# Replacing a four-engine barrier between attention and token mixing by single waits, with small matrices and first transposes moved ahead of it

### What does this kernel compute?

```python
# 1: attention, for each of 4 x 8 heads
scores = scale * q @ k.T + minimum(bias, 0)       # causal
attn = softmax(scores); y = attn @ v
# 2: mixing of tokens, then of channels
xt = x.transpose(0, 2, 1)
h = xt @ U @ V                                    # U: 576 x 32, V: 32 x 576
u = x + h.transpose(0, 2, 1)
x = u + maximum(u @ w_ch1, 0) @ w_ch2             # 512 -> 2048 -> 512
# 3: attention experts on x, with gate weights, to (4, 576, 512)
```

### What was edited?

The barrier is removed. GpSimd builds the small matrices before it scales the last two pairs, not after. TensorE transposes the first four tiles of batch 0 inside the flush, before the last head's value products, and the fifth behind them; ScalarE and VectorE split those four tiles inside their flush too, ahead of the last head's addition. For that the token buffers are put at other addresses. Single waits take the barrier's place: for the last pair's scaling before batch 3's tokens (and the last tile of batch 2) and before the first weights are split, for the last additions before the first mixed product, and for the last use of a PSUM bank. The mixed products of a batch are spread differently over its tiles.

```diff
-    for i, (dst, offset) in enumerate(((xnhi, late_half[0]), (xnlo, late_half[1]), (xnhi, late_half[2]),
-                                       (xnlo, spare_at))):
+    behind = weights_at + 3 * FT * DM * 4 + 2 * DM * 4
+    for i, (dst, offset) in enumerate(((xnhi, late_half[2]), (xnlo, behind), (xnhi, late_half[0]), (xnlo, late_half[1]))):
...
+        MIXED = ((), (), (0, 1, 2), (3, 4, 5), (6, 7))
...
-        def barrier(e):
-
-            e.drain().then_inc(phase_done, 1)
-            e.wait_ge(phase_done, 4)
...
             bodies(pool, phA, values_a)
-            scale_rows(2 * BODIES_A - 2, 0)
-            scale_rows(2 * BODIES_A - 1, 1)
 
             pool.memset(U3hi[:, :, :].bitcast(F32), 0.0)
...
             pool.tensor_tensor(Vst[low, :], Vn[low, :], Vst[low, :], ALU.subtract).then_inc(m_cut, 1)
-            barrier(pool)
+            pool.wait_ge(m_cut, 1)
+            scale_rows(2 * BODIES_A - 2, 0)
+            scale_rows(2 * BODIES_A - 1, 1)
...
-        def pe_flush(pe, ph):
+        def pe_flush(pe, ph, between=lambda: None):
...
                 pe_pv(pe, ph, d, -2, PV_STEPS[2, LAG])
+            between()
             pe.wait_ge(ph.pt_lo, 20 * d)
             pe_first_queries(pe, ph, d, -1, ptp[0]).then_inc(ph.transposed, 1)
             pe_pv(pe, ph, d, -1, tuple(range(NT)))
...
-            pe_flush(pe, phA)
-            barrier(pe)
...
+            def first_tokens():
+
+                pe.wait_ge(phA.scaled, 2 * BODIES_A - 2)
+                for t in range(NT - 1):
+                    token_tile(0, t)
+
+            pe_flush(pe, phA, first_tokens)
...
+                if n == 0:
+                    pe.wait_ge(phA.o_done, 4 * BODIES_A)
...
-            for t in range(NT):
-                token_tile(0, t)
+            token_tile(0, NT - 1)
             pe.wait_ge(m_cut, 1)
+
+            pe.wait_ge(phA.pt_lo, 20 * BODIES_A + 1)
             for b in range(B):
...
                     if b + 1 < B:
+                        if b + 1 == B - 1 and t == 0 or b + 1 == B - 2 and t == NT - 1:
+                            pe.wait_ge(phA.scaled, 2 * BODIES_A)
                         token_tile(b + 1, t)
...
-                    if b and t:
-                        for n in (2 * t - 2, 2 * t - 1):
+                    if b:
+                        for n in MIXED[t]:
                             mixed((b - 1) * 2 * DT + n)
...
             act_first_queries(act, -1, ptp[0]).then_inc(ph.pt_hi, 1)
+            between()
             act_low_part(act, ph, d, -1)
...
-            act_flush(act, phA)
-            barrier(act)
...
-            tokens(0)
+            act_flush(act, phA, lambda: tokens(0, range(NT - 1)))
+            tokens(0, range(NT - 1, NT))
...
                 if b < 2:
+                    if b == 0:
+
+                        act.wait_ge(phA.scaled, 2 * BODIES_A)
                     weights(b)
...
             dve_first_queries(dve, phA, D_A, -1, ptp[0]).then_inc(phA.pt_lo, 1)
+            for t in range(NT - 1):
+                token_low(0, t)
             dve_add(dve, phA, D_A, -1)
-            barrier(dve)
...
-            for t in range(NT):
-                token_low(0, t)
+            token_low(0, NT - 1)
+
+            dve.wait_ge(phA.o_done, 4 * D_A)
```

More of the change, by code:

```diff
@@ L206, in attention_moe_experts_kernel @@
     xnhi, xnlo = [], []
-    for i, (dst, offset) in enumerate(((xnhi, late_half[0]), (xnlo, late_half[1]), (xnhi, late_half[2]),
-                                       (xnlo, spare_at))):
+    behind = weights_at + 3 * FT * DM * 4 + 2 * DM * 4
+    for i, (dst, offset) in enumerate(((xnhi, late_half[2]), (xnlo, behind), (xnhi, late_half[0]), (xnlo, late_half[1]))):
         place["at"] = offset
         dst.append(sb(f"xn{i}", [P, NT, DM], F32R))
+    assert behind >= phase_a_end and behind + NT * DM * 4 <= late_half[3] and late_half[2] >= attention_end + 2 * 2 * NT * 2 * D * 4
     place["at"] = late_half[3]
@@ L275, in attention_moe_experts_kernel @@
         O = psum("O", [P, 2, 512])
-        phase_done = sem("phase_done")
         burst_set = sem("burst_set")
@@ L1210, in act_step, with act_flush @@
             act_exp(act, ph, c, d, NT * g + i)
-        def act_flush(act, ph):
+        def act_flush(act, ph, between=lambda: None):
             d = ph.bodies
@@ L1258, in _, with tokens @@
             bodies(act, phA, body_a)
-            act_flush(act, phA)
-            barrier(act)
             banks = [slot[0][:, 0, :], slot[0][:, 1, :], slot[1][:, 0, :], slot[1][:, 1, :]]
-            def tokens(b):
-                for t in range(NT):
+            def tokens(b, ts=range(NT)):
+                for t in ts:
                     n = b * NT + t
@@ L1597, in inputs @@
                     last.then_inc(u_lo, 1)
-            for t in range(NT):
+            D_A = phA.bodies
+            for m in range(LAG + 1):
+                dve_pt(dve, phA, D_A, m)
+                if m == LAG - 1:
+                    dve_invert(dve, phA, D_A, 0)
+            dve_factor_rows(dve, phA, D_A, 0, phA.pt_hi, 20 * D_A, ptp[1])
+            dve_add(dve, phA, D_A, -2)
+            dve.wait_ge(phA.pt_hi, 20 * D_A + 1)
+            dve_first_queries(dve, phA, D_A, -1, ptp[0]).then_inc(phA.pt_lo, 1)
+            for t in range(NT - 1):
                 token_low(0, t)
+            dve_add(dve, phA, D_A, -1)
+            token_low(0, NT - 1)
+            dve.wait_ge(phA.o_done, 4 * D_A)
             for b in range(B):
```

### What does the profiler show before the change?

How to read it: one execution, slowest core, us unless ns; L and a number is a source line. 1 busy time by engine, 2 the same in 40 slices (tenths; PEclk the granted TensorE clock), 3 DMA queues, 4 the chain that set the end, 5 groups by cost and what they waited for, 6 DMA issues and landing times.

```text
span 981.0 us, 16793 instructions
## 1 busy us (share of the span) xinstructions
PE 902.3 (92%) x5228; PEld 762.1 (78%) x5228; DVE 498.1 (51%) x1279; ACT 447.2 (46%) x1146; POOL 191.5 (20%) x246
## 2 busy tenths in 40 slices
PE   7899989899959999999999999999989898979896
PEld 4777777777747788888888888888988787969775
DVE  4787888888838634221131122112155676575762
ACT  3787777777835323211020111011145565656662
POOL 3445454444330000000000000000015142150300
PEclk9999999999979999999999999999989898989987
DMA  8655565655301132300000000000001111112111
GB/s 202 150 137 155 133 156 134 153 136 149 82 25 43 49 123 86 87 1 1 1 1 1 0 1 1 1 1 1 1 1 49 35 31 44 50 46 70 43 59 64
DMA packets 94852, 61.31 MB, mean 62 GB/s; under 512 B 68288, under 2 KB 76720, under 8 KB 94800
## 3 DMA queue, kind: packets, MB, share of 16 engines
q1 hardware_dynamic: 93600, 60.33, 23.4%
q10 hardware_dynamic: 1200, 0.30, 0.1%
HBM read 41.53 MB, written 4.92 MB: 47 GB/s over the span
## 4 chain that ended last, share of the span: by engine, by line
PE 83%; issue 7%; DVE 4%; ACT 3%; DMA 2%; POOL 1%; SPq 0%; POOLq 0%; DVEq 0%; ACTq 0%
PE slot L830 11%; PE slot L831 11%; PE slot L832 11%; PE ptp L874 8%; PE ptp L830 7%; PE ptp L832 7%; PE ptp L831 7%; PE O L904 6%; PE slot L854 5%; PE slot L855 4%; PE slot L955 2%; PE ptp L888 1%; PE slot L858 1%; PE slot L996 1%; PE slot L960 1%
## 5 line engine op out<-in xcount | busy, mean ns | idle before, releaser
L1621 DVE SCALAR_TENSOR_TENSOR hlo<-ptp,hhi 128x512 fp32r<-128x512 f32 (+1 forms) x80 | 51.0, 638 | 282.6 <-ACT hhi L1312 282.6
L1312 ACT ACTIVATE hhi<-ptp 128x512 fp32r<-128x512 f32 (+1 forms) x80 | 44.4, 555 | 324.4 <-PE ptp L832 324.4
L1172 ACT ACTIVATE Pb<-biased,row_min 64x576 f32<-64x576 f32 (+4 forms) x240 | 144.8, 603 | 94.3 <-DVE row_min L1420 92.5
L874 PE MATMUL ptp<-identf,Pb 128*128 128x128 f32 (+1 forms) x720 | 115.1, 269 | 43.4 <-issue 41.8
L1431 DVE TENSOR_TENSOR PTlo<-ptp,PThi 128x320 fp32r<-128x320 f32 (+4 forms) x240 | 116.2, 485 | 20.3 <-ACT PThi L1185 16.3
L874 PEld LDWEIGHTS ptp<-identf,Pb 128*128 128x128 f32 (+1 forms) x720 | 72.8, 142 | 64.1 <-issue 58.4
L830 PE MATMUL slot<-hhi,w2hi 128*128 128x512 f32 (+1 forms) x320 | 117.9, 368 | 0.3 <-DVE hlo L1621 0.3
L832 PE MATMUL ptp<-uhi,w1lo 128*128 128x512 f32 (+1 forms) x320 | 117.7, 368 | 0.0
L832 PE MATMUL slot<-hhi,w2lo 128*128 128x512 f32 (+1 forms) x320 | 117.7, 368 | 0.0
L830 PE MATMUL ptp<-uhi,w1hi 128*128 128x512 f32 (+1 forms) x320 | 117.7, 368 | 0.0
L831 PE MATMUL ptp<-ulo,w1hi 128*128 128x512 f32 (+1 forms) x320 | 117.7, 368 | 0.0
(11 more groups left out here) (165 smaller groups left out, 1781.6 us busy)
## 6 DMA issues: line engine op xcount, KB each, us to landing
KX<-QK SPq DMA_DIRECT2D x48, 288.0 KB, 4.0
ncum<-neg_cum SPq DMA_DIRECT2D x32, 288.0 KB, 3.9
norm<-factors SPq DMA_DIRECT2D x48, 144.0 KB, 3.0
qkn<-in_q SPq DMA_DIRECT2D x32, 128.0 KB, 3.1
vn<-in_v SPq DMA_DIRECT2D x32, 128.0 KB, 3.0
w1raw<-in_moe_w_ch SPq DMA_DIRECT2D x16, 256.0 KB, 2.9
w2raw<-in_moe_w_ch SPq DMA_DIRECT2D x16, 256.0 KB, 3.1
out<-osb SPq DMA_DIRECT2D x16, 256.0 KB, 2.0
```

What stands on the lines that cost most here:

```text
L874: last = pe.transpose(ptp[n % 2][:, j * w:(j + 1) * w], Pb[i][0:w, j * P:(j + 1) * P], identf[0:w, 0:w])
L1172: act.activation(Pb[i][0:w, 0:n], biased[0:w, m % 2, 0:n], ACT.Exp, bias=row_min[0:w, m % 10:m % 10 + 1], scale=-1.0, accum_out=row_sum[u] ...
L1621: dve.scalar_tensor_tensor(out=hlo[f % 2][:, 0:n], in0=hidden_bank(c, f), scalar=0.0, in1=hhi[f % 2][:, 0:n], op0=ALU.max, op1=ALU.subtrac ...
```

### What were the times without the change?

| what | value |
|---|---|
| time, median of 3 runs | 979.53 us (979.01 to 980.94) |
| the profiled execution's own time | 983.14 us |
| its span in the trace | 981.0 us |
| TensorE busy | 902.3 us (92%) |
| VectorE, ScalarE, GpSimd busy | 498.1, 447.2, 191.5 us |
| mean granted TensorE clock | 0.965 |
| TensorE busy from 284 to 292 us | 0.00 us |

### Faster or slower?

The edit saved 1.1% of the run time.

The changed kernel takes 969.42 us (968.5 to 970.92, 4 runs) against 979.84 us (979.01 to 980.94, 4 runs) for the kernel before: 10.4 us less, a ratio of 0.9894 (95% interval 0.9877 to 0.9912). The profiled execution took 969.02 us, with a span of 967.0 us. The profiled execution of the kernel before was longer than any of its four timed ones (983.14 us), so spans differ by more, 14.0 us.

The account below looks back on a forecast made before the run. GpSimd's work, barrier and transposes held TensorE for 14.32 us on the chain; less 0.88 and 2.34 or 0.96 us, the gain is 11.1 or 12.5 us. It took 12 us: 967.5 us, between 965.0 and 970.0.

Parts of the forecast that it names:

- the forecast's sum: Between last value product and first mixing product: 14.32 us between two useful TensorE products, all on the chain that ends last.
- The small matrices fit into GpSimd's pause: Before scaling pair 14 GpSimd idles 11.02 us; the matrices with their passes take some 6.6 us, so they fit.
- The barrier and the transposes: Before mixing: barrier goes, pair 15's scaling needed only by fourth batch; sixteen of 24 transposes move ahead, 0.88 us left.
- The clock at the seam: Around the last value products: gain 11.1 us at clock 0.50; 12 us taken, as the clock falls but comes back.
- Its other branch: Clock stays up at the last value products: gain 12.5 us, then value products shorten by about another microsecond.
- The forecast's way to 981 us: Mixing stage: clock stays at half through most, about 13 us of products take twice as long; slower had chance 0.02.
- The new order of the mixed products moves them little: Later mixing stage: it keeps its own waits for VectorE, and the new product order changes them little.

### Why was the prediction right, and what it missed?

The forecast was 967.5 us, in a range of 965.0 to 970.0 us, and the time is 969.42 us. The main cause is the one it named. Between the last value product of the attention and the first product of the mixing stage stood the load of the last pair's normalizing rows, GpSimd's scaling of the last pair, its making of the small matrices, the barrier and 24 transposes, 14.1 us in series in the trace (14.3 us by the forecast's sum). TensorE did nothing before the transposes, and from 284 to 292 us VectorE worked for only 0.42 us and ScalarE not at all. The change takes nearly all of it off the chain: the first mixing product starts at 283.32 us instead of 297.15 us, 13.83 us earlier. The new order of the mixed products, together with a fall of the clock late in the mixing stage, then gives back 5.2 us before the channel network begins.

- **The small matrices fit into GpSimd's pause: right.** They lie from 263.4 to 270.0 us, before the scaling of the pair before the last, which starts at 274.39 us against 274.45 us before. Moved alone, with the barrier kept, they bring the mixing stage 5.1 us nearer and the time to a ratio of 0.9931 (0.9905 to 0.9956). VectorE was not slowed by it: from 263 to 274 us it was busy for 9.10 us in both traces, with GpSimd busy for 0.42 us before and 6.74 us after. The Trainium skill ("SBUF — State Buffer", section "SBUF: two separate sides") says that the two engines share a port pair which one of them holds for a whole instruction, and names VectorE operations with two SBUF inputs, against a GpSimd operation that reads SBUF, among those that ask for it. Most of VectorE's work in that stretch reads one input from PSUM; no run here shows such a block.
- **The barrier and the transposes: right.** The barrier's own cost was about 0.1 us, from the end of GpSimd's last operation at 292.56 us to the first transpose at 292.68 us; it cost time by making the first batch wait for the scaling of the last pair, which only later work needs. Single waits let mixing begin before the last pair is scaled (284.91 us). The forecast had that scaling needed only by the fourth batch; ScalarE's first split of weights waits for it too, but starts only at 289.49 us, when the scaling had long ended. The forecast did not name the load of the last pair's normalizing rows, which held GpSimd's scaling until 284.44 us and went off the chain with it. From the kernel with the small matrices moved alone to the changed one with its tokens behind the value products, mixing comes another 6.0 us nearer, and with the tokens moved ahead a further 2.7 us. 5.1, 6.0 and 2.7 us make the 13.8 us. No run takes the barrier away alone: the middle step also holds the new buffer addresses.
- **The clock at the seam: mis-sized, to the good.** The forecast let it fall to half and come back, and took 12 us off. It stayed at 1.00, where before it was 0.50 from 280 to 282 us: the sixteen moved transposes took 1.80 us, and TensorE's work on the last head behind them took 2.00 instead of 3.60 us, 1.6 us less where the forecast had about one. Its other branch, with the clock up, had 12.5 us and that microsecond, which is close to the measured 13.83 us. The forecast's way to 981 us, a clock at half through most of the mixing stage, did not come either: it stood at 1.00 until about 314 us. With these transposes put back behind the value products it fell to 0.50 again. The Trainium skill ("TensorE: Matmul & The Clock Gate", section "What's actually happening") has the clock follow how busy the array was of late. The traces agree in direction: none of four with the pause filled fell here, three of four with the pause open did.
- **"The new order of the mixed products moves them little": wrong.** This is the step that failed: the forecast put the new order at nothing. The stretch from the first mixing product to the channel network grew from 30.61 to 35.79 us. Three products in a row on two buffers of PSUM, the memory that TensorE writes, make TensorE wait for VectorE's addition before it has sent off the next tile. The period of a batch went from 8.8 to 10.2 us, twice, at a granted clock of 1.00 in both kernels: 2.9 us of the loss stand without any help from the clock, and with the old order put back the period is 8.8 us again. The waits for the additions went from 3.9 to 7.4 us in all. With the old order put back in the changed kernel the waits are 3.9 us and the stretch 30.62 us; with the new order alone in the kernel before, the stretch is 36.02 us and the time 985.39 us against 981.48 us (ratio 1.0034, 1.0003 to 1.0065).
- **The clock late in the mixing stage: not foreseen.** It fell to half at about 314 us, after TensorE had been busy for 1.76 of 4 us, and the first products of the channel network still ran at it. That costs about 2 us in the stage, by two traces of the changed kernel with the old order, 30.62 us without the fall and 32.55 us with it, and 0.9 us behind it. It fell in all four traces with the new order and in two of four with the old one, so at most the order makes it likelier.
- **The sum.** 13.8 us at the start of mixing, less 5.2 us there and 0.9 us at half clock behind it, leave 7.8 us at the end of the channel network in the two traces, before and changed. The timed gain is 10.4 us. The rest lies in the third layer, which the change does not touch and whose length differs between traces by up to 7 us; the trace of the kernel before was one of the long ones. It was short in five of six traces in which the clock fell late in mixing and long in the two in which it did not, so some of the loss there may come back later; this was not tested, and why the third layer was shorter in the changed kernel stays open. Measured again, the changed kernel's ratio was 0.9903 (0.9874 to 0.9932), and 0.9867 (0.9832 to 0.9903) with the old order beside it, so the price of the order in the time of the whole, some 3.5 us, is likely but not sharply measured; the waits, read from every trace, are.

That the time lies inside the range, near its upper end, is in part luck. The gain at the seam was taken too small, 12 instead of 13.8 us, and the loss of some 6 us behind it was not seen. What the two left at the end of the channel network, 7.8 us, is less than the 9.5 us that the range asked for at its upper end; a shorter third layer, which the forecast did not have, made up the rest.

### What carries over to other kernels?

When a barrier makes all engines wait for the slowest one's preparations, look for that engine's earlier idle time and move what needs no late data there; then wait for each result only where it is used. Do not judge a reordering by its counts: follow which buffer each product needs next and what stands ahead of its release on the other engine. Here two products in a row on two buffers ran on with the next tile; a third tied TensorE to VectorE's queue.

### What did the hardware show that was not expected?

- The granted clock after the same pause differs between executions of like code: TensorE waited 0.80 us before the last value products in both, and from 280 to 282 us the clock was 0.50 in the kernel before and 1.00 in the one with only the small matrices moved.
- The load of the last pair's normalizing rows took 2.95 us in the trace of the kernel before and 3.87 us in that of the kernel with only the small matrices moved, and stood on the chain both times.
- A barrier of four engines cost about 0.1 us by itself: 0.12 us from the end of the last engine's last operation to TensorE's next one.
- The third layer took between 251.1 and 258.2 us with the same instructions, at a mean granted clock of 0.92 in the trace of the changed kernel (251.1 us) and 0.90 in that of the same kernel with the old order (258.2 us).
